# Blank rows by plain transfers of the sync engine, and an earlier second part of rows, in a fused attention and two-MoE kernel

### What does this kernel compute?

```python
# attention: per head, state[d, e] decays by w[d]
y[t] = r[t] @ (state + outer(u * k[t], v[t]))
state = w[:, None] * state + outer(k[t], v[t])

# gated layer, d_model 384, d_ff 1536
x = (sigmoid(x @ w_gate) * (x @ w_val)) @ w_out

# experts: E = 8, w1 384x1024, w2 1024x384
logits = normalise(x) @ normalise(expert_emb).T / tau
e = argmax(logits); p = softmax(logits)[e]
out[token] = p * (relu(x @ w1[e]) @ w2[e])
```

### What was edited?

The blank rows of each region are written by a plain transfer of the sync engine to a row number read from memory, instead of an indirect scatter of GpSimd with 128 computed row numbers. VectorE writes the eight row numbers as integers in one row, instead of adding the lane and converting a 128x8 table. The sync engine's order was: four weight pieces of slot 2's expert, rows of slot 1, rows of slot 2, the other four pieces. It is now: blank rows of expert 0, rows of slot 1, four pieces, blank rows of the other experts, rows of slot 2, the other four pieces. VectorE makes the low parts of slot 1's rows after two pieces, where it did so after six.

```diff
@@ memory for the row numbers
-        pad_at = sb("pad_at", [P, E])
-        pad_i = sb("pad_i", [P, E], I32)
+        pad_row_i = int_room[:, at:at + E]
@@ sync engine
+            def pad(e, done):
+                to = bass.ds(sp.value_load(pad_row_i[0:1, e:e + 1], min_val=0, max_val=E * REG), P)
+                sp.dma_start(routed[to, :], pad_rows).then_inc(done, 16)
+
+            sp.wait_ge(pad_row, 2)
+            sp.wait_ge(pads_ready, 1)
+            pad(0, first_pad)
             sp.wait_ge(plan_slots, 1)
+            load_rows(sp, 1, all_scattered)
             load_slot(1, range(RING))
-            load_rows(sp, 1, all_scattered)
+            for e in range(1, E):
+                pad(e, pads_out)
@@ GpSimd, last group
-                    hidden_lo(0, lambda f: last_scatter(G, half) if f == 1 else None)
-                    for e in range(1, E):
-                        pad(e, pads_out)
+                    hidden_lo(0, lambda f: scatter(G, half, 2) if f == 1 else None)
...
-            def pad(e, done):
-                g.indirect_dma_start(routed[:, :], bass.IndirectOffsetOnAxis(pad_i[:, e:e + 1], 0), pad_rows, None,
-                                     bounds_check=last_row, oob_is_err=False).then_inc(done, 16)
...
-            def last_scatter(G, half):
-
-                pool.wait_ge(pad_row, 2)
-                pool.wait_ge(pads_ready, 1)
-                pool.sem_inc(begun, 1)
-                pad(0, first_pad)
-                scatter(G, half, 2)
@@ VectorE, last group
-                    ve.tensor_scalar(pad_at[:, :], filled[:, :], lane[:, 0:1], None, ALU.add).then_inc(pad_step, 1)
-                    dve.wait_ge(pad_step, 1)
-                    ve.tensor_copy(pad_i[:, :], pad_at[:, :]).then_inc(pads_ready, 1)
+                    ve.tensor_copy(pad_row_i, filled[0:1, :]).then_inc(pads_ready, 1)
                     scale(G, half, 2)
@@ VectorE, after the plan
             plan_order()
-            split_expert(range(W1P + 2), EW, 1)
+            split_expert(range(2), EW, 1)
             for c in range(KC):
                 rows_lo(1, c)
-            split_expert(range(W1P + 2, EPC), EW, 1)
+            split_expert(range(2, EPC), EW, 1)
```

More of the change, by code:

```diff
@@ L213, in fused_kernel @@
         first_of = int_room[:, at + 1 + (LAST + 1) * CT:at + 1 + (LAST + 1) * (CT + 1)]
-        assert at + 1 + (LAST + 1) * (CT + 1) <= DM
+        at += 1 + (LAST + 1) * (CT + 1)
+        pad_row_i = int_room[:, at:at + E]
+        assert at + E <= DM
         toks = Z[:, :, :, :].rearrange("p a q d -> p (a q d)").bitcast(I32)[:, 0:(LAST + 2) * CT]
@@ L300, in fused_kernel @@
         toks_kept = sem("toks_kept")
-        pad_step, pads_ready = sem("pad_step"), sem("pads_ready")
+        pads_ready = sem("pads_ready")
         pad_row = sem("pad_row")
```

### Where does the old version spend its time?

How to read it: one execution, slowest core, us unless ns; L and a number is a source line. 1 busy time by engine, 2 the same in 40 slices (tenths; PEclk the granted TensorE clock), 3 DMA queues, 4 the chain that set the end, 5 groups by cost and what they waited for, 6 DMA issues and landing times.

```text
span 823.1 us, 18071 instructions
## 1 busy us (share of the span) xinstructions
PE 790.5 (96%) x7340; PEld 763.1 (93%) x7340; DVE 447.7 (54%) x1104; ACT 275.5 (33%) x582; POOL 378.0 (46%) x396
## 2 busy tenths in 40 slices
PE   7899999999999999999999999999489999999997
PEld 6799999999999999999999998998489999999997
DVE  6677564465455445545546444156458557656740
ACT  1344332232232223223223322354135335334541
POOL 3587255345427416515615533315435255346534
PEclk8999999999999999999999999999789999999999
DMA  9964113213202303212211200321735435544301
GB/s 272 299 192 122 41 59 91 60 40 89 82 20 89 95 24 89 63 51 79 80 41 53 72 1 30 97 77 61 237 116 183 155 104 179 175 127 154 106 29 53
DMA packets 77943, 82.06 MB, mean 100 GB/s; under 512 B 5420, under 2 KB 75186, under 8 KB 77857
## 3 DMA queue, kind: packets, MB, share of 16 engines
q1 hardware_dynamic: 71312, 67.81, 26.9%
q0 software_dynamic: 3856, 11.23, 3.7%
q10 hardware_dynamic: 2688, 1.84, 0.8%
HBM read 69.63 MB, written 11.49 MB: 99 GB/s over the span
## 4 chain that ended last, share of the span: by engine, by line
PE 86%; POOL 5%; DMA 3%; issue 3%; DVE 2%; ACT 0%; SPq 0%; ACTq 0%; POOLq 0%
PE ps L1582 34%; PE ps L1603 18%; PE ps L1648 13%; PE ps L1671 11%; PE ps L1504 2%; PE ps L1687 2%; PE ps L1527 1%; PE ps L1511 1%; PE ps L1535 1%; PE ps L1611 1%; PE ps L1697 1%; DMA rk_in<-in_k 1%; POOL weights L705 1%; POOL routed L754 1%; PE ps L1541 1%
## 5 line engine op out<-in xcount | busy, mean ns | idle before, releaser
L1582 PE MATMUL ps<-x_groups,weights 128*128 128x384 f32 x1728 | 316.9, 338 | 3.3 <-POOL weights L705 1.8
L1582 PEld LDWEIGHTS ps<-x_groups,weights 128*128 128x128 f32 x1728 | 297.6, 188 | 6.0 <-issue 2.3
L736 POOL TENSOR_TENSOR hT<-gate,hT 128x384 fp32r<-128x384 f32 x96 | 104.0, 1086 | 130.4 <-ACT hT L882 124.5
L1603 PE MATMUL ps<-weights,hT 128*128 128x392 f32 x864 | 160.8, 344 | 0.0
L1603 PEld LDWEIGHTS ps<-weights,hT 128*128 128x128 f32 x864 | 152.5, 188 | 0.4
L799 POOL TENSOR_TENSOR hT<-first_room,hT 128x256 fp32r<-128x256 f32 (+8 forms) x72 | 78.7, 1097 | 118.5 <-ACT hT L958 118.2
L1648 PE MATMUL ps<-x_groups,weights 128*128 128x256 f32 (+8 forms) x648 | 115.8, 338 | 10.9 <-DVE x_groups L1261 10.9
L1254 DVE TENSOR_TENSOR gate<-ps,gate 128x384 f32<-128x384 f32 x96 | 53.4, 557 | 127.5 <-PE ps L1582 120.3
L1648 PEld LDWEIGHTS ps<-x_groups,weights 128*128 128x128 f32 x648 | 109.2, 195 | 12.7 <-DVE x_groups L1261 11.1
L1671 PE MATMUL ps<-hT,weights 128*128 128x256 f32 (+7 forms) x576 | 103.2, 333 | 1.0 <-POOL hT L799 0.8
L1671 PEld LDWEIGHTS ps<-hT,weights 128*128 128x128 f32 x576 | 94.3, 189 | 3.5 <-POOL hT L799 2.0
(11 more groups left out here) (230 smaller groups left out, 940.9 us busy)
## 6 DMA issues: line engine op xcount, KB each, us to landing
staged<-in_moe_w SPq DMA_DIRECT2D x32, 384.0 KB, 3.9
h_f<-in_moe_w SPq DMA_DIRECT2D x16, 384.0 KB, 4.9
A_room<-in_moe_w SPq DMA_DIRECT2D x16, 384.0 KB, 4.8
rk_raw<-in_rt SPq DMA_DIRECT2D x21, 256.0 KB, 3.6
rk_raw<-in_kt SPq DMA_DIRECT2D x21, 256.0 KB, 4.0
weights_room<-routed SPq DMA_DIRECT2D x27, 192.5 KB, 2.7
v_in<-in_v SPq DMA_DIRECT2D x22, 192.0 KB, 2.3
rk_in<-in_r SPq DMA_DIRECT2D x21, 192.0 KB, 2.4
```

The lines of the kernel that those rows point to most:

```text
L736: g.tensor_tensor(hT_lo[:, f, :], gate[:, f % 2, :], hT_hi[:, f, :].bitcast(F32), ALU.subtract).then_inc(hlo_ready, 1)
L1582: ins = te.matmul(ps[:, bank[f % 2], 0:GT], wt[:, c, fs], x[:, half, c, :], start=(c == 0 and m == 0), stop=(c == KC - 1 and m == 2))
L1603: ins = te.matmul(ps[:, BX2[i], 0:XW], h[:, f, ts], wt[:, f, :], start=(f == 0 and m == 0), stop=(f == FC - 1 and m == 2))
```

### What were the times without the change?

| | |
|---|---|
| median of 3 runs | 826.35 us (824.58 to 829.93) |
| profiled execution, its own time | 824.87 us |
| span in the profile | 823.1 us |
| TensorE busy | 790.5 us (96%) |
| VectorE, GpSimd, ScalarE busy | 447.7, 378.0, 275.5 us |
| mean granted TensorE clock | 0.979 |

### Faster or slower?

Faster: a run takes 0.73% less time than it did.

| | before | changed |
|---|---|---|
| median | 827.21 us (13 runs) | 821.26 us (13 runs, 817.66 to 823.72) |
| profiled execution, its own time | 824.87 us | 821.44 us |
| span in the profile | 823.1 us | 819.7 us |
| mean granted TensorE clock | 0.979 | 0.979 |

The ratio is 0.9927, 95% interval 0.9914 to 0.9941: about 6 us faster, where 13 were forecast, and outside the range that was given.

What follows compares the result with a forecast made beforehand. TensorE's idle time at expert 0's second part was taken to count: of 14.2 us of waits some 10 are gained, plus about 3 us coming back, 13 us off 826.35 us. Forecast 813.3 us, range 808.5 to 819.5.

Steps and rivals of the forecast that it cites:

- The step that the old waits share one origin and both go: At expert 0's second part, the 3.3 us rows wait and 10.9 us low-parts wait have one origin and go.
- The step on when the third part's rows leave: On the sync engine, blank rows land near 586 and the third part's rows leave by 588.5.
- The forecast's 9 us for the 72 matmuls: The second part's hidden step on TensorE takes 9 us or a little less, to 592.5.
- The term for the low parts: After the first output block, TensorE waits about 4 us for third-part low parts, behind four splits ending near 599.5.
- The term of 3 us that the stretch would give back: About 3 us come back: no low clock in the stretch, GpSimd's last scatter and low parts about 1 us earlier.
- The 1 us from GpSimd's shorter work: GpSimd's last scatter and low parts come about 1 us earlier, within the about 3 us coming back.

### Why was the prediction wrong?

The forecast was 813.3 us (range 808.5 to 819.5), the changed kernel took 821.26 us against 827.21 us. The direction was right, the size less than half. Two steps failed: TensorE's low clock was to go with the long waits and stayed, and a wait of 2.6 us for the third part's rows stood nowhere in the sum.

**What caused the measured gain.** VectorE makes the low parts of the second part's rows behind two split weight pieces and no longer behind six. In the old kernel with this one edit the time was 819.07 us, ratio 0.9918; in the changed kernel with this edit undone it was 828.26 us, ratio 1.0018. The other half of the change, blank rows by the sync engine and rows ahead of pieces, brought nothing: with blank rows put back on GpSimd's scatters the time was 818.34 us (ratio 0.9907), and the stretch up to the third part's hidden step was as long (50.4 us against 50.3).

In what follows, times of the changed kernel's profile are put on the old kernel's scale where it is said, by taking off 2.37 us. By so much it lags at the start of the first part's hidden step (561.71 us in the old profile, 564.08 in the other), which lies ahead of all that the change touches and is called the anchor.

**The step that the old waits share one origin and both go: right.** The wait of 3.3 us for the second part's rows and that of 10.9 us for their low parts are both gone in the changed kernel.

**The step on when the third part's rows leave: the time right, but a wait was missed.** They were to leave by 588.5, behind blank rows landed near 586. On the old scale the last blank rows left at 585.0 (584.57 in the old kernel) and landed at 588.4 (588.2 there), and the third part's rows left at 588.7. So moving the blank rows to the sync engine did not bring them sooner. The sum held no wait for these rows: left at 588.5 and landed 3 us later, they would have been there before the hidden step's end at 592.5, and it went straight to the output block. But the rows are four tiles, of which the last left 1.95 us behind the first (592.99 and 591.04 in the profile), and the hidden step ended sooner, at 590.9 on the old scale. The first thing that TensorE does next is to turn those rows. It had them at 593.5: 2.6 us of idle time. The forecast's 9 us for the 72 matmuls was not what its rate gives (54 in 7.2 us make 9.6), but it was near the measured 8.8.

**The term for the low parts: the wait was right, the times in it were early.** Pieces 4 to 7 left at 591.7 (on the old scale) and not near 590. The four splits took 6.0 us in a row (597.97 to 603.99 in the profile) and ended at 601.6, where the forecast had 595 plus four times 1.5 us come out at 599.5 instead of 601. The wait itself was 4.15 us where about 4 were forecast, since the first output block also began and ended late; that the size came out is luck. In sum 14.2 us of waits became 6.8: 7.4 us gained, not 10.

**The term of 3 us that the stretch would give back: this step failed most.** About 1 us of the 3 was to come from GpSimd and the rest from TensorE's clock, on the view that the low clock would go with the long waits. It did not go, it moved. In the old kernel the 72 matmuls of the second part's hidden step took 12.1 us (1.57 + 2.98 + 7.57) behind 3.3 us and around 10.9 us of idle time; in the changed kernel they took 8.8 us (2.51 + 6.26): 3.3 us gained. But two output blocks of 24 matmuls behind the new waits took 4.36 and 5.42 us where an undisturbed one takes 2.91: 4.0 us lost. (The slow turnings of rows cost 0.7 us in the old kernel and 0.6 in the changed one.) The windows show that it is the clock. Each line has its bounds, its length, TensorE's busy time and matmuls, and then the granted clock, third figure from the end; the old kernel first and then the changed one:

```profile
588.30:599.00 10.70, 0.00 (x0) 0.50 0.71 224
599.00:602.00 3.00, 2.90 (x13) 0.50 0.76 250
602.00:605.00 3.00, 3.00 (x17) 0.51 0.66 212
605.00:609.50 4.50, 4.50 (x43) 1.00 0.10 33
```

```profile
593.30:595.88 2.58, 0.00 (x0) 1.00 0.78 214
595.88:598.20 2.32, 2.32 (x18) 0.84 0.98 347
598.20:600.65 2.45, 2.45 (x12) 0.50 1.04 342
600.65:604.80 4.15, 0.00 (x1) 0.50 0.85 263
604.80:611.00 6.20, 6.19 (x30) 0.50 0.38 117
611.00:614.40 3.40, 3.40 (x32) 0.98 0.38 114
```

In the old kernel the clock was at 0.50 (1.2 of 2.4 GHz) while TensorE stood for 10.7 us and for 6 us of work behind it. In the changed kernel it was still at 1.00 during the short wait of 2.6 us and fell to 0.50 in the work behind it, stayed there through the wait of 4.2 us, and came back only at the end of the next output block. So waits of 2.6 and 4.2 us cost as much clock as those of 3.3 and 10.9. A single wait of 3.84 us did the same: in the changed kernel with all blank rows written first, the clock was 1.00 during it and 0.53 in the 4.6 us behind it, and the 72 matmuls took 12.3 us. The Trainium skill, page "TensorE: Matmul & The Clock Gate", section "What's actually happening", has 1.2 GHz as the clock of an idle array; the trace agrees for the long wait, with 0.50 while TensorE stood.

**The 1 us from GpSimd's shorter work: 0.4 us.** From the anchor to the end of the first part's output blocks the old kernel takes 20.06 us and the changed one 19.63.

**A loss at the very end, not forecast.** From the start of the last scatter of output rows to the end of the span the kernels in which the sync engine writes the blank rows take 5.8 us, those in which GpSimd does 4.4 us (818.73 to 823.1 in the old kernel, 813.91 to 819.7 in the changed one, and the same in every variant that I ran). That is 1.4 us, which comes with the blank rows' new writer. Through what it comes no run here shows.

The sum, remade: 7.4 us of waits, less 0.7 us of clock (3.3 gained, 4.0 lost), plus 0.4 us from GpSimd, less 1.4 us at the end, is 5.7 us. The times show about 6. Of the 7 us that are missing to the forecast's 13, some 2.7 are the clock, 2.6 the wait for the third part's rows, 1.4 the end and 0.6 GpSimd.

**Where the missing time lay.** With the third part's low parts made ahead of the four w2 pieces its hidden step came 5.4 us sooner, but 4.7 us were given back, since the pieces' rooms came free later and TensorE waited 2.9 us at the next slot. What did help was the order of issues: with all blank rows written first, mostly in time in which the sync engine waits for the plan anyway, the third part's rows left 5.7 us earlier and the kernel took 814.95 us, ratio 0.9851. So the residual waits were made by seven transfers, issued 1.09 to 1.35 us apart ahead of the rows, and by the 3.4 us to the last one's landing. The Trainium skill, page "DMA: Bandwidth & Descriptors", section "Anatomy of one DMA — SWDGE (gpsimd) path", fits a transfer by about 2.0 us plus its bytes at 436 GB/s, most of the 2 us being the receipt of the last write; by that fit, which is for GpSimd's path, the 197 KB of blank rows would be 2.45 us, an estimate. The last one took 3.42 us here, with the transfer of blank rows ahead of it still under way.

### What carries over to other kernels?

When a wait is removed, follow the engine to the very next thing that it needs and give that its own arrival time; here the first thing after the freed hidden step was the next rows, and they were 2.6 us late. Take clock losses as following the waits, short ones too: as long as idle time is left anywhere in the stretch, count nothing back for the clock unless each remaining wait has been priced with the slow matmuls behind it (here waits of 2.6 and 4.2 us cost 4.0 us in two output blocks). And try each half of a two-part change alone in thought first: an in-order engine's queue (here four splits ahead of three short operations) can hold the whole gain, and moving small transfers from one engine to another holds none while the same consumer waits for the last of them.

### What was not expected of the hardware?

A plain transfer with its address read from memory keeps the sync engine 1.09 us (1.35 at the most among the seven): 0.27 us for the load of the number, 0.15 us for the arithmetic on it and 0.33 us for the transfer's own instruction, the rest between them. GpSimd's scatters of the same 128 rows took it 0.97 to 1.58 us each plus 0.3 us between them. It could start them 2.8 us sooner, so the move saved nothing: the last of them left at 584.57 us, and the last plain transfer at 585.0 on the same scale. The waits of 2.6 and 3.84 us passed with the clock still at 1.00, and the clock fell in the work behind them. Different executions of the same code were granted different clocks between 20 and 40 us: in the seven profiles, of the old kernel, the changed one and five variants, the start of the first part's hidden step lies at 561.7 to 562.2 us where that clock was 0.88 or 0.89 and at 563.6 to 564.7 us where it was 0.66 to 0.75. Between the old and the changed kernel's profiles the shift is 2.4 us, which is 40% of the effect that was measured here; only a common anchor behind it makes two profiles comparable.
